# Both counts on ScalarE's queue, the global keys' distances on GpSimd, and mixes and bias tables in alternate steps

### Which function is being tuned?

```python
scores = scale * np.matmul(q, k.transpose(0, 1, 3, 2))
rel = pos[:, None] - pos[None, :]
is_global = pos[None, :] < int(n_global)
is_local = (rel >= 0) & (rel < int(n_local))
keep = is_global | is_local
dist = np.where(is_global & ~is_local, float(n_local), np.abs(rel).astype(np.float32))
scores = np.where(keep, scores - slopes[:, None, None] * dist, -1e9)   # softmax, then @ v
...
xk = mu_k * x + (1.0 - mu_k) * x_prev          # x: attention output, by token
xr = mu_r * x + (1.0 - mu_r) * x_prev
k = np.maximum(xk @ w_k, 0.0)
x = 1.0 / (1.0 + np.exp(-(xr @ w_r))) * (k * k @ w_v)
...
return x + np.maximum(xn @ w_ch1, 0.0) @ w_ch2  # xn: layer norm of x, times g_ln
```

### What was edited?

The load of `n_global` moves from SyncE's queue, where it stood ahead of the first cell's load, to ScalarE's queue, behind `n_local`; the one semaphore for both becomes two. The global keys' distances (five operations, 128 columns wide or less) move from VectorE to GpSimd; VectorE converts `n_local` for itself and joins both parts. The tables of biases from the seventh on move from steps 6 to 9 to steps 7, 9, 11 and 13; the first block's mixes move from cells 5, 6, 10, 11 to cells 5, 7, 9, 11 (on VectorE one step later each: 6, 8, 10, 12), with the rounding rests in between. The first unit of weights is loaded and rounded one cell earlier, the first rest of weights made one cell later.

```diff
@@ -56,9 +56,11 @@
         counts_i = sb("counts_i", [P, 4], I32)
         tests, flag = sb("tests", [P, 4]), sb("flag", [P, 1], I32)
         words, carry = sb("words", [P, 2, 2]), sb("carry", [P, 2, 2])
+        near_w = sb("near_w", [P, 2])
         numbers = sb("numbers", [P, 2])
         n_glob, n_loc = numbers[:, 0:1], numbers[:, 1:2]
         low_glob, low_loc = words[:, 0, 0:1], words[:, 1, 0:1]
+        near_loc = near_w[:, 0:1]
         bank = ctx.enter_context(nc.psum_tensor("bank", [P, 8, 512], F32))
 
         att = ExitStack()
@@ -114,8 +116,9 @@
             return a.rearrange("p b n -> p (b n)")
 
 
-        pool_const, const, tab, tab_act, even, exact, om_done = (sem(n) for n in ("pool_const", "const", "tab", "tab_act", "even", "exact", "om_done"))
-        d_const, d_counts = sem("d_const"), sem("d_counts")
+        pool_const, const, glob_done, tab, tab_act, even, exact, om_done = (
+            sem(n) for n in ("pool_const", "const", "glob_done", "tab", "tab_act", "even", "exact", "om_done"))
+        d_const, d_local, d_global = sem("d_const"), sem("d_local"), sem("d_global")
         d_qk, d_v = ([sem(f"{n}{slot}") for slot in range(4)] for n in ("d_qk", "d_v"))
         s_full, pv_done = ([sem(f"{n}{u}") for u in range(2)] for n in ("s_full", "pv_done"))
         top, probs_done, pT_full, pT_act, pT_dve, den_done, recip_done, spread, spread_full, scale_done, xT_done = (
@@ -136,7 +139,7 @@
 
 
         POOL_IDENT, POOL_REL, POOL_COL, POOL_ALL = 2, 3, 4, 8
-        C_DIST, C_ALL = 16, 17
+        C_DIST, C_ALL = 12, 13
 
 
 
@@ -145,8 +148,9 @@
         S_BANK, P_BANK, O_BANK = (0, 1, 2, 3), (4, 5), (6, 7)
         STEPS = CELLS + 3
         WARM = 16
-        MIX_AT, LOW_OF = (5, 6, 10, 11, 15, 16, 20, 21), {8: 0, 9: 1, 13: 2, 14: 3, 18: 4, 19: 5}
-        WEIGHTS_AFTER, WEIGHTS_AT, LOW_AT = (6, 14, 18), (7, 17, 22), (12, 23)
+        MIX_AT, LOW_OF = (5, 7, 9, 11, 15, 16, 20, 21), {8: 0, 10: 1, 12: 2, 14: 3, 18: 4, 19: 5}
+        WEIGHTS_AFTER, WEIGHTS_AT, LOW_AT = (5, 14, 18), (6, 17, 22), (13, 23)
+        TABLE_AT = (0, 1, 2, 3, 4, 5, 7, 9, 11, 13)
 
         def cell_at(c):
             blk, pair = divmod(c, PAIRS)
@@ -396,7 +400,6 @@
             sp.dma_start(raw[u % NW][:, :].rearrange("p (c n) -> p c n", **shape), x).then_inc(d_w[u % NW], 16)
 
         def sync(sp):
-            sp.dma_start(counts_i[:, 0:2], n_global.bitcast(I32).partition_broadcast(P)).then_inc(d_counts, 16)
             for c in range(CELLS):
                 load_cell(sp, c)
                 if c == 4:
@@ -409,6 +412,19 @@
                 load_unit(sp, u)
 
 
+        def pool_glob(po):
+            po.wait_ge(pool_const, POOL_COL)
+            po.tensor_copy(m_c[:, 0:P], col_i[:, :]).then_inc(glob_done, 1)
+            po.wait_ge(d_global, 16)
+            po.wait_ge(d_local, 16)
+            po.tensor_copy(words[:, :, :].rearrange("p n w -> p (n w)"), counts_i[:, :]).then_inc(glob_done, 1)
+            po.wait_ge(glob_done, 2)
+            po.tensor_scalar(m_c[:, 0:P], m_c[:, 0:P], low_glob[:, :], NEG_DIST, ALU.is_ge, ALU.mult).then_inc(glob_done, 1)
+            po.wait_ge(glob_done, 3)
+            po.tensor_scalar(glob_d[:, :], m_c[:, 0:P], low_loc[:, :], None, ALU.max).then_inc(glob_done, 1)
+            po.wait_ge(glob_done, 4)
+            po.tensor_copy(dist[:, 0:G], glob_d[:, 0:G]).then_inc(glob_done, 1)
+
         def pool_even(po):
             po.wait_ge(const, C_DIST)
             for to, fr, w in ((0, G + L, P - L), (P - L, G, L), (P, 0, G), (P + G, G + P, L)):
@@ -478,6 +494,7 @@
             for x in probs:
                 po.memset(x[:, :, WG:2 * P], 0.0).then_inc(pool_const, 1)
             po.wait_ge(pool_const, POOL_ALL)
+            pool_glob(po)
             for c in range(CELLS):
                 pool_den(po, c)
                 if c >= 1:
@@ -779,11 +796,13 @@
 
         def act_table(ac):
             ac.wait_ge(const, C_DIST)
+            ac.wait_ge(glob_done, 5)
             for h in range(2):
                 ac.activation(table["odd"][:, h, :], dist[:, :], ACT.Copy, scale=table_scale(h)).then_inc(tab_act, 1)
 
         def scalar(ac):
-            ac.dma_start(counts_i[:, 2:4], n_local.bitcast(I32).partition_broadcast(P)).then_inc(d_counts, 16)
+            ac.dma_start(counts_i[:, 2:4], n_local.bitcast(I32).partition_broadcast(P)).then_inc(d_local, 16)
+            ac.dma_start(counts_i[:, 0:2], n_global.bitcast(I32).partition_broadcast(P)).then_inc(d_global, 16)
             act_table(ac)
             for i in range(STEPS + 1):
                 if 0 <= i - 3 < CELLS:
@@ -944,24 +963,19 @@
             ve.memset(eps[:, :], 1e-6).then_inc(const, 1)
             ve.wait_ge(pool_const, POOL_REL)
             ve.tensor_copy(rel[:, :], rel_i[:, :]).then_inc(const, 1)
-            ve.wait_ge(pool_const, POOL_COL)
-            ve.tensor_copy(m_c[:, 0:P], col_i[:, :]).then_inc(const, 1)
             ve.memset(dist_first[:, P - L:P + G], NEG_DIST).then_inc(const, 1)
             ve.wait_ge(const, 4)
             ve.tensor_scalar(m_a[:, :], rel[:, :], 0.0, NEG_DIST, ALU.is_lt, ALU.mult).then_inc(const, 1)
-            ve.wait_ge(const, 7)
+            ve.wait_ge(const, 6)
             ve.tensor_tensor(m_a[:, :], rel[:, :], m_a[:, :], ALU.max).then_inc(const, 1)
-            ve.wait_ge(d_counts, 32)
-            ve.tensor_copy(words[:, :, :].rearrange("p n w -> p (n w)"), counts_i[:, :]).then_inc(const, 1)
+            ve.wait_ge(d_local, 16)
+            ve.tensor_copy(near_w[:, :], counts_i[:, 2:4]).then_inc(const, 1)
+            ve.wait_ge(const, 8)
+            ve.tensor_scalar(m_b[:, :], rel[:, :], near_loc[:, :], NEG_DIST, ALU.is_ge, ALU.mult).then_inc(const, 1)
             ve.wait_ge(const, 9)
-            ve.tensor_scalar(m_b[:, :], rel[:, :], low_loc[:, :], NEG_DIST, ALU.is_ge, ALU.mult).then_inc(const, 1)
-            ve.tensor_scalar(m_c[:, 0:P], m_c[:, 0:P], low_glob[:, :], NEG_DIST, ALU.is_ge, ALU.mult).then_inc(const, 1)
+            ve.tensor_tensor(dist[:, G:WG], m_a[:, :], m_b[:, :], ALU.max).then_inc(const, 1)
             ve.wait_ge(const, 10)
-            ve.tensor_tensor(dist[:, G:WG], m_a[:, :], m_b[:, :], ALU.max).then_inc(const, 1)
-            ve.wait_ge(const, 11)
-            ve.tensor_scalar(glob_d[:, :], m_c[:, 0:P], low_loc[:, :], None, ALU.max).then_inc(const, 1)
-            ve.wait_ge(const, 13)
-            ve.tensor_copy(dist[:, 0:G], glob_d[:, 0:G]).then_inc(const, 1)
+            ve.wait_ge(glob_done, 5)
             own = dist[:, G + L:WG]
             ve.tensor_tensor(dist_first[:, 0:P - L], own[:, 0:P - L], glob_d[:, 0:P - L], ALU.min).then_inc(const, 1)
             ve.tensor_tensor(dist_first[:, P + G:WG], own[:, P - L:P], glob_d[:, P - L:P], ALU.min).then_inc(const, 1)
@@ -986,8 +1000,8 @@
                     dve_mix(ve, 0, MIX_AT.index(i - 1), 1)
                 if i - 3 in MIX_AT[6:]:
                     dve_mix_lo(ve, 0, MIX_AT.index(i - 3), 1)
-                if i + 1 < len(TABLES):
-                    dve_table(ve, i + 1)
+                if i in TABLE_AT:
+                    dve_table(ve, TABLE_AT.index(i) + 1)
                 if i == 4:
                     dve_flag(ve)
                 elif i == 6:
```

### Where does the old version spend its time?

The page is one execution under the profiler, slowest core; times in us unless marked ns, Lnnn a source line. Parts: engine busy times, 40 slices in busy tenths (PEclk is TensorE's granted clock), DMA queues, the critical chain, the costliest instruction groups (busy, mean ns, idle before and its releaser), DMA issues.

```text
span 534.0 us, 7636 instructions
## 1 busy us (share of the span) xinstructions
PE 523.6 (98%) x2752; PEld 422.8 (79%) x2752; DVE 208.8 (39%) x516; ACT 248.9 (47%) x497; POOL 235.2 (44%) x169
## 2 busy tenths in 40 slices
PE   7999999999999999999999999999999999999997
PEld 5878887888778888888887788888888888888885
DVE  6898874526974022200179750222052012221002
ACT  6889884657565434412155654443233213333110
POOL 2467665434433443534435243444433534435341
PEclk9999999999999999999999999999999999999999
DMA  5656651233223323223253223233232235232302
GB/s 177 196 156 193 196 167 48 80 101 97 82 77 96 103 80 118 80 87 110 80 182 94 79 80 113 85 83 115 79 108 87 82 94 183 79 118 80 87 32 79
DMA packets 40983, 56.85 MB, mean 106 GB/s; under 512 B 4080, under 2 KB 25584, under 8 KB 40944
## 3 DMA queue, kind: packets, MB, share of 16 engines
q1 hardware_dynamic: 39072, 53.20, 32.5%
q10 hardware_dynamic: 1872, 3.15, 1.7%
HBM read 53.19 MB, written 3.15 MB: 105 GB/s over the span
## 4 chain that ended last, share of the span: by engine, by line
PE 86%; DVE 8%; ACT 3%; issue 2%; DMA 1%; ACTq 0%; DVEq 0%
PE bank L633 12%; PE bank L636 12%; PE bank L632 12%; PE bank L592 12%; PE bank L579 8%; PE bank L581 8%; PE bank L550 5%; PE bank L530 4%; PE bank L515 4%; PE bank L586 3%; PE bank L584 3%; DVE x_f L882 3%; ACT x_f L721 1%; PE bank L648 1%; DVE stats L919 1%
## 5 line engine op out<-in xcount | busy, mean ns | idle before, releaser
L469 POOL TENSOR_TENSOR wlo<-raw,whi 128x1024 fp32r<-128x1024 f32 x78 | 189.1, 2425 | 249.9 <-PE bank L636 126.7
L712 ACT ACTIVATE whi<-raw 128x1024 fp32r<-128x1024 f32 x75 | 79.4, 1058 | 118.3 <-PE bank L636 118.3
L633 PE MATMUL bank<-whi,up_lo 128*128 128x512 f32 x240 | 94.5, 394 | 0.0
L904 DVE SCALAR_TENSOR_TENSOR up_lo<-bank,up_hi 128x512 fp32r<-128x512 f32 x48 | 33.2, 692 | 114.6 <-ACT up_hi L754 114.6
L632 PE MATMUL bank<-whi,up_hi 128*128 128x512 f32 x192 | 75.8, 395 | 0.0
L636 PE MATMUL bank<-wlo,up_hi 128*128 128x512 f32 x192 | 75.7, 394 | 0.0
L579 PE MATMUL bank<-z_hi,whi 128*128 128x512 f32 x192 | 75.6, 394 | 0.0
L581 PE MATMUL bank<-z_lo,whi 128*128 128x512 f32 x192 | 75.5, 393 | 0.0
L754 ACT ACTIVATE up_hi<-bank 128x512 fp32r<-128x512 f32 x48 | 28.7, 597 | 79.3 <-PE bank L592 79.3
L939 DVE SCALAR_TENSOR_TENSOR x_tok<-bank,rstd,x_tok 128x512 f32<-128x512 f32 x12 | 9.0, 751 | 116.0 <-PE bank L636 116.0
L633 PEld LDWEIGHTS bank<-whi,up_lo 128*128 128x128 f32 x240 | 45.1, 188 | 10.5
(11 more groups left out here) (100 smaller groups left out, 757.2 us busy)
## 6 DMA issues: line engine op xcount, KB each, us to landing
raw<-in_moe_w_ch SPq DMA_DIRECT2D x48, 512.0 KB, 3.6
qk_cell<-in_qk_cells SPq DMA_DIRECT2D x24, 308.0 KB, 3.8
raw<-in_moe_w_k SPq DMA_DIRECT2D x12, 512.0 KB, 3.5
raw<-in_moe_w_v SPq DMA_DIRECT2D x12, 512.0 KB, 3.5
v_cell<-in_v_cells SPq DMA_DIRECT2D x24, 192.0 KB, 2.4
raw<-in_moe_w_r SPq DMA_DIRECT2D x6, 512.0 KB, 3.5
out<-x_tok ACTq DMA_DIRECT2D x12, 256.0 KB, 2.2
counts_i<-in_n_local ACTq DMA_DIRECT2D x1, 1.0 KB, 2.3
```

The source lines that it names most:

```text
L469: po.tensor_tensor(wlo[u % 2][:, :], raw[u % NW][:, :], whi[u % NW].bitcast(F32), ALU.subtract).then_inc(w_lo, 1)
L633: pe.matmul(o, x_lo_[:, f, ts], hi[:, w], start=False, stop=False, skip_group_check=True)
L712: ac.activation(whi[u % NW], raw[u % NW][:, :], ACT.Copy).then_inc(w_hi, 1)
L904: ve.scalar_tensor_tensor(up_lo[:, tile, :], g_bank(use), 0.0, up_hi[:, tile, :].bitcast(F32), ALU.max, ALU.subtract).then_inc(up_lo_done, 1)
```

### What were the times without the change?

| what | before |
|---|---|
| time, median of 3 runs (lowest to highest) | 536.3 us (536.11 to 536.8) |
| time of the profiled execution | 536.06 us |
| its span | 534.0 us |
| TensorE matmul busy | 523.6 us (98%) |
| VectorE busy | 208.8 us (39%) |
| ScalarE busy | 248.9 us (47%) |
| GpSimd busy | 235.2 us (44%) |

### What was predicted before the run?

TensorE was taken as the bound from about 12 us to the end, busy 98% of the span. 536.3 - 0.65 (step near 28 us) - 0.4 (start) gave about 535.2 us, 8 times in 10 between 534.5 and 536.2 us.

### Did it help?

Change in run time: +0.53%.

The changed kernel takes 539.53 us (median of 4 runs, 538.8 to 539.92) against 536.2 us for the kernel before (now 4 runs; 536.3 us was the median of the first 3); the ratio is 1.0053 with a 95% interval of 1.0035 to 1.0072. It is slower, where 535.2 us and a gain were forecast.

A forecast was written before the change was run, and what follows sets the result against it.

The forecast's parts named there:

- The gain in the middle: Step near 28 us: mix and table no longer in one step, 0.65 us gained of TensorE's 0.74 us idle.
- the landing of `n_global`: At the start, behind `n_local` on ScalarE's queue: lands at 3.45 us undisturbed, taken as 3.6, against 4.13 before.
- GpSimd's four operations: At the start, after the landing: four dependent operations, two of 128 columns at some 0.4 us each, together about 1.5 us.
- the first table: At the start: begins at 5.5 us against 5.89, after VectorE's 0.4 us of joining; 0.4 us gained, all on the path.
- the strongest way to a slower end: Start: `n_global` near 5 us behind bulk loads, GpSimd over 2 us; 1.4 us lost, 0.65 back: 537.1 us.
- the chance of 0.05: Whole kernel: chance given to a result slower by over 0.2%; faster by over 0.2% had 0.52, within 0.2% 0.43.

The follow-up runs named there:

- the alternate steps alone: The kernel before with only the mixes, tables and first weights moved to the change's steps; 535.43 us against 536.22 us, ratio 0.9991.

### Why was the prediction wrong?

The main cause: with the load of `n_global` moved from SyncE's queue to ScalarE's, the cells' bulk loads are issued at 0.74 us instead of 1.18 us, and both counts land late, the last one at 5.90 us instead of 4.13. Moving that load alone, with the distances left on VectorE and the alternate steps in place, takes the kernel from 535.43 to 538.74 us: 3.31 us, with the fall of TensorE's clock that follows the longer wait.

- **The gain in the middle was right.** The prediction saw 0.74 us of TensorE's idle time in a step where VectorE did a mix and a table in a row, and counted 0.65 us of it as gained. With the alternate steps alone the kernel took 535.43 us against 536.22 us, 0.79 us less (interval from 1.07 us less to 0.11 us more); in its trace, as in that of the changed kernel, 0.90 us come back between the first and the last cell.
- **The step that failed was the landing of `n_global`.** The prediction took the 2.3 us that `n_local` needed in the trace before, added 0.4 us for the later issue, allowed 0.15 us for bulk loads in the way, and put the landing at 3.6 us. It landed at 5.90 us, 2.30 us later. The 2.3 us had been measured with the cells' loads issued at 1.18 us, behind both counts; the change let them go at 0.74 us, and then even `n_local`, first on its own queue and issued at the same time as before, took 4.4 us. In the four traced kernels with the bulk loads issued at 1.18 us or later the last count was there by 4.1 to 4.6 us; in the four with them at 0.74 us it was there at 5.9 to 6.0 us. Holding the bulk loads back, with both counts still on ScalarE's queue, brought `n_global` to 4.52 us and the time to 537.73 us. So 1.38 of the 2.30 us are the bulk loads' earlier issue, the disturbance that the prediction priced at 0.15 us. The other 0.92 us stay open: the shared queue may have a part in them, and the 2.3 us was the shortest of three landings of `n_local` with the bulk loads at 1.18 us (2.3, 2.6 and 3.4 us). The Trainium skill's page "DMA: Bandwidth & Descriptors", section "Queues, rings and completion order", says that ScalarE's and SyncE's queues feed the same 16 DMA engines and that a completion count lands only after all earlier writes of that DMA engine, from whatever queue. By that rule the count of a small load can be held up by bulk writes that the same DMA engines made before it for another queue; the 4.4 us against 2.3 us agree with it, though no run here shows which step of the transfer waited.
- **GpSimd's four operations were sized too small.** The prediction scaled the two of 128 columns to 0.4 us each from one of 512 columns (1.57 us) and had 1.5 us for the four. They took 0.73 and 0.61 us, and the four with their gaps 2.0 us, where VectorE needs 0.28 us for each of the two. Behind the landing the first table came after 2.56 us, where the prediction had 1.9 (1.5 and VectorE's 0.4) and the kernel before 1.76. With `n_global` back on SyncE's queue and the distances still on GpSimd, the kernel took 536.84 us, 1.41 us above the alternate steps alone, ScalarE's second wait and in some runs the clock included. The time did not scale with the columns: with a quarter of the 512 columns the two operations took 0.46 and 0.39 of the 1.57 us.
- **ScalarE's function table was not reckoned with.** ScalarE got a second wait before its first activation. The load of its function table (1.28 us), which ran at 1.17 us during the wait, came to stand behind it at 8.03 us. Without that second wait the load ran at 1.66 us and the second cell's scores started 0.36 us earlier, of which 0.09 us was left at the first weighted sums. The Trainium skill's page "ScalarE: Activation LUTs", section "What ACT_TABLE_LOAD costs", gives about 1283 ns for such a load; the trace's 1.28 us agrees.
- **TensorE's clock was not reckoned with.** Idle for 4.87 us, TensorE had a granted clock of 0.52 between 10 and 15 us, about the lower of its two levels (1.2 of 2.4 GHz), and took 1.92 us for the second cell's scores and 1.97 us for the transposes, where 1.05 and 1.10 us are usual. With 24 unused transposes in the gap the same scores, at the same start, took 1.05 us; the first weighted sums came 0.93 us earlier and the time was 538.49 us, 1.04 us less.

Summed at the first weighted sums: 1.77 us of landing and 0.80 us of GpSimd's chain make the first table 2.57 us late, ScalarE's table adds 0.32 us (the second scores are 2.89 us late), and the slow clock 0.92 us: 3.81 us, of which the alternate steps give back 0.90 us. The remaining 2.91 us stand against 3.33 us between the medians and 2.74 us between the two profiled executions. The parts are read along one path and are not prices of their own: the late landing alone brought the slow clock with it. In the prediction's terms, the first table was forecast for 5.5 us and started at 8.46: 2.30 us of the miss are the landing and 0.66 us the work behind it.

The prediction did name a late landing, near 5 us, with GpSimd over 2 us, as the strongest way to a slower end, and put it at 537.1 us. The mechanism was that one; its size was short, since the landing came at 5.90 us and the clock and ScalarE's table came on top, and the chance of 0.05 was far too low for a landing that rested on one row of another arrangement.

### What carries over to other kernels?

A few bytes that everything waits for should be issued before any bulk load on any queue: a queue of its own did not keep `n_local` apart from bulk loads issued at the same time (4.4 us, against 2.3 to 3.4 us with the bulk issued 0.44 us later). The landing time of a load in a trace holds only for the order of issue in that trace. A delay at the start can be paid again, here by nearly 1 us of slow matmuls, and a second wait in front of ScalarE's first activation took the load of its function table along, from 1.17 to 8.03 us.

### What was not expected of the hardware?

- The same 1 KB load (`n_local`), alone on its queue, issued at 0.73 us with the bulk at 1.18 us, landed after 2.3, 2.6 and 3.4 us in three kernels that differ only in later work. With the bulk loads at 0.74 us, and `n_global` behind it on its queue, it took 4.4 us in every one of four kernels.
- The second cell's scores ran at half speed in one kernel whose granted clock reads 1.00 there: with the bulk loads held back they took 1.92 us from 9.56 us on, while the rows of both stretches (5 to 10 and 10 to 15 us) read 1.00. In the first microseconds the duration of a known matmul told more than the granted clock.
- One kernel, with `n_global` on SyncE's queue and the distances on GpSimd, had runs near 536.8 us and near 538.1 us on one chip, with mean granted clocks of 0.997 and 0.994. The traced run is of the longer ones: TensorE stood idle 2.91 us before the second cell's scores, and the granted clock was 0.50 between 10 and 15 us. No run of the shorter ones was traced, so what parts them is open.
